# Hashing each head with four wide products instead of six, and the helper engines' work dealt out anew

### What is the reference?

```python
q_bits = (einsum('bhsd,dk->bhsk', q, proj) > 0)      # 6 bits per token
k_bits = (einsum('bhsd,dk->bhsk', k, proj) > 0)
mask = bucket(q_bits)[..., :, None] == bucket(k_bits)[..., None, :]
scores = where(mask, (q @ k.T) / 8, -1e9)
attn = exp(scores - max(scores)); attn /= sum(attn) + 1e-9
x = (attn @ v)                                       # tokens x 512
x = (s * relu(x @ w_in) ** 2 + b) @ w_out            # 512 -> 2048 -> 512
h = x @ w_in2
out = (h * clip(h + 3, 0, 6) / 6) @ w_out2
```

### What does the change do?

The projection's high and low columns are laid side by side in one weight tile, `proj_both`, so one product with the high part of the tokens gives the rows of high·high and low·high together; a second product, with `proj_high`, adds high·low to the former. A window on the tile picks the rows for each half of the tokens. One group of terms stands in the bank from row 0 and the other from row 64: ScalarE copies the second negated to `z_low`, VectorE compares the first with it (a > -b in place of a + b > 0), and GpSimd turns the result to 0, 1 or penalties with a scale and a shift for each row. TensorE's value products wait for the comparison and no longer for the weighing. The read of the second half of the value products moves from ScalarE to VectorE, and the high part of x from ScalarE to GpSimd. VectorE fills the new tables and weight tiles at the start.

```diff
-ZR2 = HD + ZR
+ZR2 = KROW + 4 * BITS
+ZW = KROW + P
...
+        z_low, z_bit = act_raw[0][0:ZR2, 0:HALF], act_raw[1][0:ZR2, 0:HALF]
...
-        def proj_at(w, c):
-            return proj_w[:, w, HD:HD + P] if c == 0 else proj_w[:, w, 0:P]
+        def window(tile, c):
+            return tile[:, KROW:KROW + P] if c == 0 else tile[:, 0:P]
...
+            def weigh_bits(h):                                   # GpSimd
+                pool.wait_ge(z_bit_done, h)
+                if h >= 2:
+                    pool.wait_ge(bits_placed[(h - 1) % 2], all_bits_placed(h - 1))
+                g.tensor_scalar(bits[:], z_bit, bit_scale[0:ZR2], bit_shift[0:ZR2], ALU.mult, ALU.add
+                                ).then_inc(bits_done, 1)
+
+            def x_high(pair):
+                pool.wait_ge(whole_done, pair + 1)
+                whole = even[pair % 2][:].rearrange("r (t p) -> r t p", p=BW)[:, :, 0:P]
+                g.tensor_scalar(x_hi[:, pair_cols(pair)].rearrange("r (t p) -> r t p", p=P), whole, 1.0, 1.0,
+                                ALU.mult, ALU.mult).then_inc(x_hi_done, 1)
...
                 if t == 0 and h % 2 and h >= 5:
+                    x_high((h - 5) // 2)
                     x_low((h - 5) // 2)
...
+                if i == 4:
+                    pool.wait_ge(weigh_done, 16)
+                    weigh_bits(1)
+                if t == 1 and h and h + 1 < NH:
+                    weigh_bits(h + 1)
                 if t == 1 and h:
                     flags(h - 1)
...
+            def hash_low(h):                                     # ScalarE
+                act.wait_ge(z_ready, h + 2)
+                sc.activation(z_low, out_acc[HD:HD + ZR2, 0:HALF], ACT.Copy, scale=-1.0).then_inc(z_low_done, 1)
...
-                if t == 4 and h:
-                    read_products(h - 1, 1)
+                if i == 2:
+                    hash_low(1)
+                if t == 5 and h + 2 < NH:
+                    hash_low(h + 2)
                 if i < NU:
                     exponential(i)
...
-                if t == 5 and h % 2 == 0 and 4 <= h:
-                    x_high((h - 4) // 2)
...
             def hash_bits(h):                                    # VectorE
-                dve.wait_ge(z_ready, h + 2)
+                dve.wait_ge(z_low_done, h)
                 if h >= 2:
-                    dve.wait_ge(bits_placed[(h - 1) % 2], all_bits_placed(h - 1))
-                vec.tensor_scalar(bits[:], out_acc[0:ZR2, 0:HALF], threshold[0:ZR2], weight[0:ZR2],
-                                  ALU.is_gt, ALU.mult).then_inc(bits_done, 1)
+                    dve.wait_ge(bits_done, h - 1)
+                vec.scalar_tensor_tensor(z_bit, out_acc[0:ZR2, 0:HALF], 1.0, z_low, ALU.mult, ALU.is_gt
+                                         ).then_inc(z_bit_done, 1)
+
+            def read_second_half(h):
+                dve.wait_ge(pv_ready, 2 * h + 2)
+                if h % 2 == 0 and h >= 4:
+                    dve.wait_ge(x_lo_done, h // 2 - 1)
+                if h % 2 and h >= 3:
+                    dve.wait_ge(rest_odd, (h // 2) * 16)
+                    dve.wait_ge(odd_moved, (h // 2) * 16)
+                vec.tensor_copy(home(h)[:, OW // 2:OW], out_acc[:, 0:OW // 2]).then_inc(c1_read, 1)
...
+            vec.memset(words(proj_both[:]), 0.0).then_inc(blank_done, 1)
+            vec.memset(words(proj_high[:]), 0.0).then_inc(blank_done, 1)
...
             for c in range(2):
+                vec.memset(bit_scale[c * KROW:(c + 1) * KROW], -PENALTY).then_inc(weigh_done, 1)
+                vec.memset(bit_shift[c * KROW:(c + 1) * KROW], 0.0).then_inc(weigh_done, 1)
+            dve.wait_ge(weigh_done, 4)
...
+            dve.wait_ge(blank_done, 2)
+            for to, part in ((proj_both[:, KROW:], 0), (proj_both[:, KROW + HD:], 1), (proj_high[:, KROW:], 0)):
+                for k in range(2):
+                    vec.tensor_copy(to[0:HD, k * BITS:(k + 1) * BITS], words(proj_w[0:HD, part, 0:BITS])
+                                    ).then_inc(wide_done, 1)
+                    vec.tensor_copy(to[HD:P, (2 + k) * BITS:(3 + k) * BITS],
+                                    words(proj_w[HD:P, part, KROW + BITS:KROW + 2 * BITS])).then_inc(wide_done, 1)
...
+                if t == 4 and h and i < NU:
+                    read_second_half(h - 1)
...
             def hash_products(h):                                # TensorE
                 pe.wait_ge(lo_done, h)
                 if h == 1:
                     pe.wait_ge(first_bits, 4)
+                    pe.wait_ge(wide_done, 12)
                 else:
-                    pe.wait_ge(bits_done, h - 1)
+                    pe.wait_ge(z_bit_done, h - 1)
...
-                    for w, a in ((0, hi), (1, hi), (0, lo)):
-                        m = mm(out_acc[:, 0:HALF], proj_at(w, c), a[h % 2][:, cols], start=n == 0, stop=n == 5)
+                    for w, a in ((proj_both, hi), (proj_high, lo)):
+                        m = mm(out_acc[:, 0:HALF], window(w, c), a[h % 2][:, cols], start=n == 0, stop=n == 3)
...
             def value_products(h, part):
...
-                        pe.wait_ge(bits_done, min(h + 2, NH - 1))
+                        pe.wait_ge(z_bit_done, min(h + 2, NH - 1))
```

More of the change, by code:

```diff
@@ L124, in build @@
         proj_sign = sb("proj_sign", [P, ZR])
-        proj_w = sb("proj_w", [P, 2, HD + P], F32R)
-        threshold = sb("threshold", [P, 1])
-        weight = sb("weight", [P, 1])
+        proj_w = sb("proj_w", [P, 2, P], F32R)
+        proj_both, proj_high = sb("proj_both", [P, ZW], F32R), sb("proj_high", [P, ZW], F32R)
+        threshold = sb("threshold", [ZR, 1])
+        weight = sb("weight", [ZR, 1])
+        bit_scale, bit_shift = sb("bit_scale", [HD, 1]), sb("bit_shift", [HD, 1])
+        z_low, z_bit = act_raw[0][0:ZR2, 0:HALF], act_raw[1][0:ZR2, 0:HALF]
         s_col, b_col = sb("s_col", [P, 1]), sb("b_col", [P, 1])
@@ L145, in build @@
         first_hi, first_lo, first_parts, first_bits = sem("first_hi"), sem("first_lo"), sem("first_parts"), sem("first_bits")
-        z_ready, bits_done = sem("z_ready"), sem("bits_done")
+        z_ready, z_low_done, z_bit_done, bits_done = sem("z_ready"), sem("z_low_done"), sem("z_bit_done"), sem("bits_done")
+        blank_done, wide_done, weigh_done = sem("blank_done"), sem("wide_done"), sem("weigh_done")
         parts_placed, bits_placed = sems(2, "parts_placed"), sems(2, "bits_placed")
@@ L256, in place_bits @@
                     for c in range(2):
-                        at = c * HD + side * KROW
+                        at = c * KROW + side * 2 * BITS
                         sp.dma_start(words(x[rows, side, c * HALF:(c + 1) * HALF]), words(bits[at:at + 2 * BITS])
@@ L688, in _ @@
             vec.memset(proj_sign[HD:P, KROW + BITS:ZR], 1.0).then_inc(signs_done, 1)
[L691 to L694, removed]
+            vec.memset(threshold[:], 0.0).then_inc(rows_done, 1)
+            vec.memset(weight[0:KROW], 1.0).then_inc(rows_done, 1)
+            vec.memset(weight[KROW:ZR], -PENALTY).then_inc(rows_done, 1)
@@ L695, in _ @@
+            dve.wait_ge(rows_done, 3)
+            vec.memset(threshold[0:2 * BITS], -TINY).then_inc(rows_done, 1)
+            vec.memset(threshold[KROW:KROW + BITS], -TINY).then_inc(rows_done, 1)
+            dve.wait_ge(rows_done, 5)
+            vec.memset(threshold[0:BITS], 0.0).then_inc(rows_done, 1)
+            vec.memset(words(proj_both[:]), 0.0).then_inc(blank_done, 1)
+            vec.memset(words(proj_high[:]), 0.0).then_inc(blank_done, 1)
             for c in range(2):
-                vec.memset(threshold[c * HD:c * HD + BITS], 0.0).then_inc(rows_done, 1)
@@ L697, in _ @@
-                vec.memset(threshold[c * HD + KROW:(c + 1) * HD], 0.0).then_inc(rows_done, 1)
-            dve.wait_ge(rows_done, 9)
+                vec.memset(bit_scale[c * KROW:(c + 1) * KROW], -PENALTY).then_inc(weigh_done, 1)
+                vec.memset(bit_shift[c * KROW:(c + 1) * KROW], 0.0).then_inc(weigh_done, 1)
+            dve.wait_ge(weigh_done, 4)
             for c in range(2):
-                vec.memset(threshold[c * HD + KROW:c * HD + KROW + BITS], -TINY).then_inc(rows_done, 1)
+                vec.memset(bit_scale[c * KROW:c * KROW + 3 * BITS], PENALTY).then_inc(weigh_done, 1)
+                vec.memset(bit_shift[c * KROW:c * KROW + 3 * BITS], -PENALTY).then_inc(weigh_done, 1)
@@ new lines, in _ @@
+            dve.wait_ge(weigh_done, 8)
+            for c in range(2):
+                vec.memset(bit_scale[c * KROW:c * KROW + 2 * BITS], -1.0).then_inc(weigh_done, 1)
+                vec.memset(bit_shift[c * KROW:c * KROW + 2 * BITS], 1.0).then_inc(weigh_done, 1)
+            dve.wait_ge(weigh_done, 12)
+            for c in range(2):
+                vec.memset(bit_scale[c * KROW:c * KROW + BITS], 1.0).then_inc(weigh_done, 1)
+                vec.memset(bit_shift[c * KROW:c * KROW + BITS], 0.0).then_inc(weigh_done, 1)
@@ L705, in _ @@
             dve.wait_ge(proj_step, 1)
```

(8 more changed lines are left out.)

### What did one profiled run look like?

The page is one execution under the profiler, slowest core; times in us unless marked ns, Lnnn a source line. Parts: engine busy times, 40 slices in busy tenths (PEclk is TensorE's granted clock), DMA queues, the critical chain, the costliest instruction groups (busy, mean ns, idle before and its releaser), DMA issues.

```text
span 761.5 us, 10764 instructions
## 1 busy us (share of the span) xinstructions
PE 748.1 (98%) x3744; PEld 647.5 (85%) x3744; DVE 354.9 (47%) x508; ACT 425.6 (56%) x784; POOL 416.7 (55%) x385
## 2 busy tenths in 40 slices
PE   5999999999999999999999999999999999999998
PEld 4999999999988888888888888888888888888886
DVE  5888888888884443342324232332222222232222
ACT  3778888888785444454445444454444444444443
POOL 6338679668755686645454545454545454545452
PEclk9999999999999999999999999999999999999999
DMA  6476877877842543232323333323234323342321
GB/s 188 130 194 163 209 179 176 207 177 191 208 106 73 146 116 111 88 107 85 109 92 95 99 102 87 107 90 105 93 102 139 111 87 108 91 158 92 102 70 55
DMA packets 51061, 94.20 MB, mean 124 GB/s; under 512 B 11440, under 2 KB 14464, under 8 KB 51008
## 3 DMA queue, kind: packets, MB, share of 16 engines
q1 hardware_dynamic: 50848, 93.52, 43.8%
q10 hardware_dynamic: 160, 0.01, 0.0%
HBM read 66.07 MB, written 3.24 MB: 91 GB/s over the span
## 4 chain that ended last, share of the span: by engine, by line
PE 97%; DVE 1%; ACT 0%; DMA 0%; issue 0%; ACTq 0%; DVEq 0%
PE ring L873 34%; PE out_acc L856 9%; PE trans L837 9%; PE ring L895 9%; PE trans L895 9%; PE ring L897 8%; PE trans L897 8%; PE ring L825 4%; PE ring L826 4%; PE out_acc L807 2%; DVE neg_max L668 0%; DVE x_qk L720 0%; DMA proj_raw<-in_proj 0%; PE out_acc L792 0%; DVE pt_lo L678 0%
## 5 line engine op out<-in xcount | busy, mean ns | idle before, releaser
L443 POOL TENSOR_TENSOR wo_lo<-w_raw,wo_hi 128x512 fp32r<-128x512 f32 x96 | 126.1, 1313 | 254.4 <-ACT wo_hi L571 254.3
L873 PE MATMUL ring<-x_hi,wi_hi 128*128 128x512 f32 x384 | 149.5, 389 | 0.0
L873 PE MATMUL ring<-x_lo,wi_hi 128*128 128x512 f32 x384 | 149.4, 389 | 0.0
L873 PE MATMUL ring<-x_hi,wi_lo 128*128 128x512 f32 x384 | 149.4, 389 | 0.0
L578 ACT ACTIVATE act_raw<-ring 128x512 f32<-128x512 f32 x96 | 57.4, 598 | 134.7 <-PE ring L873 134.7
L438 POOL TENSOR_TENSOR wi_lo<-w_raw,wi_hi 128x512 fp32r<-128x512 f32 x96 | 124.3, 1295 | 3.5 <-ACT wi_hi L565 3.5
L745 DVE SCALAR_TENSOR_TENSOR act_raw<-act_raw,ring 128x512 f32<-128x512 f32 x48 | 33.0, 688 | 156.3 <-ACT act_raw L578 156.3
L742 DVE SCALAR_TENSOR_TENSOR act_raw<-act_raw,s_col 128x512 f32<-128x512 f32 x48 | 44.7, 930 | 131.3 <-ACT act_raw L578 131.3
L668 DVE TENSOR_REDUCE neg_max<-ring 128x1 f32<-128x768 f32 x96 | 91.5, 953 | 24.3 <-PE ring L826 22.0
L535 ACT ACTIVATE probs<-ring,neg_max 128x768 f32<-128x768 f32 x96 | 87.2, 909 | 26.3 <-DVE neg_max L668 26.3
L678 DVE TENSOR_TENSOR pt_lo<-trans,pt_hi 128x512 fp32r<-128x512 f32 x144 | 94.6, 685 | 13.0 <-ACT pt_hi L543 11.8
(11 more groups left out here) (115 smaller groups left out, 1319.5 us busy)
## 6 DMA issues: line engine op xcount, KB each, us to landing
w_raw<-in_w_in SPq DMA_DIRECT2D x96, 256.0 KB, 2.7
w_raw<-in_w_out SPq DMA_DIRECT2D x96, 256.0 KB, 2.5
raw<-in_qk SPq DMA_DIRECT2D x16, 384.0 KB, 3.5
inv_rows<-inv_dram SPq DMA_DIRECT2D x16, 384.0 KB, 4.4
y_qk<-lo SPq DMA_DIRECT2D x16, 192.0 KB, 4.6
v_raw<-in_v SPq DMA_DIRECT2D x16, 192.0 KB, 3.4
x_qk<-act_hi SPq DMA_DIRECT2D x16, 192.0 KB, 4.1
y_qk<-act_hi SPq DMA_DIRECT2D x16, 192.0 KB, 4.6
```

What stands on the lines that cost most here:

```text
L443: g.tensor_tensor(wo_lo[u % 2][:], w_raw[:, (2 * u + 1) % RW], words(wo_hi[u % 2][:]), ALU.subtract).then_inc(wo_lo_done, 1)
L873: m = mm(hid[u % 2], a[u % 2][:, w], c[:, x], start=n == 0, stop=n == 3 * KT - 1)
```

### How long did it take before?

| | before |
|---|---|
| median of 3 runs | 764.12 us (763.86 to 765.07) |
| profiled execution, its own time | 763.27 us |
| its span in the trace | 761.5 us |
| TensorE busy | 748.1 us, 98% |
| VectorE, ScalarE, GpSimd busy | 354.9, 425.6, 416.7 us |
| hash matmuls after the first head (line 807) | 90, of 384 columns |
| comparison and weighing on VectorE (line 663) | 15, median 670 ns |
| one read of half of the value products by ScalarE (line 552) | 32, median 494 ns |
| high part of x by ScalarE (line 558) | mean 842 ns |

### Faster or slower?

Change in run time: +0.39%.

| | before | changed |
|---|---|---|
| median | 763.79 us (763.28 to 765.07, 8 runs) | 766.61 us (765.46 to 768.68, 8 runs) |
| profiled execution, its own time | 763.27 us | 766.39 us |
| its span in the trace | 761.5 us | 764.7 us |

The ratio is 1.0039, 95% interval 1.0027 to 1.0052: slower by 0.4%, 7 us above the forecast and on its other side.

A forecast was written before the change was run, and what follows sets the result against it. TensorE, busy for 98% of the span, was taken to bound the kernel: 764.1 - 5.2 (saved products) + 0.5 (start fills) + 0.3 (loop stalls) gave about 759.6 us. Predicted 759.5 us, range 758.0 to 761.6.

The forecast's parts named there:

- 0.8 lost: Costs set against the saving: perhaps 0.5 us for fills at the start and 0.3 us for stalls in the loop.
- Step one: Hash products on TensorE: two fewer of six per head, 0.173 us each, give back 0.35 us a head, 5.2 in all.
- Step two: ScalarE's work across the kernel: it loses as much as it gets, so no cost was put on it.
- Step three: VectorE's small fills at the start: they take 1.39 us of idle time and perhaps 0.5 us more before the first matmul.
- The way named to the other side: Value products wait 0.5 us per head for VectorE's late comparison: 7.5 us lost, about 766.5; slower by over 0.2%: 0.06.
- the read fits into VectorE's idle time: Before the row maximum: VectorE's added read of about 0.49 us falls where it sat idle for 1.12 us.

### Why was the prediction wrong?

**The main cause.** Where the hash stands in a head, TensorE does not set the pace, so the products that the change takes out were worth almost nothing, while two pieces of work that it adds stand on the path. With four hash products instead of six and nothing else changed, the kernel before took 763.23 us against 763.96, ratio 0.9994 with an interval of 0.9984 to 1.0003; even with two products it took 762.91. What was added goes by three kernels. The changed kernel without its two costs (its twelve small copies at the start moved to the idle ScalarE, and no ScalarE copy of hash sums ahead of an exponential, so that VectorE compares with zeros) took 761.70 us, 2.0 us less than the 763.70 of the kernel before. With the copy of hash sums it took 762.84, 1.1 us more; with the twelve copies on VectorE as well, which is the change as it stands, 766.61 (the kernel before beside it 763.79), 3.8 us more. Where the forecast had 5.2 us gained and 0.8 lost, 2.0 were gained and 4.9 lost. The traces say the same by place: the first value products come 4.2 us later, and the stretch from them to the last ones is shorter by 1.0 us only. (The terms of the forecast add up to 759.7 and not to 759.6, which changes nothing.)

**Step one, "TensorE is 98% busy, so 30 products fewer give 30 steps of 0.173 us, 5.2 us": this step failed first.** The steps were right: four products took 0.71 us in place of 1.04. But the eight transposes that follow, at the end of a head, include six of the last unit's probabilities, and these wait for a chain that does not hold the hash products: scores, row maximum, exponential. With four products alone the exponential began right behind the row maximum as before, TensorE came 0.35 us earlier, and the transposes took 1.03 us in place of 0.80. The remaining 0.1 us went into the wait at the next transposes, and that wait was there before the change. It is for the exponential of the next head's first unit, whose chain runs through VectorE without a gap: a row maximum (0.96 us), two subtractions for low parts (1.28 us), the comparison of the hash (0.67 us), the next row maximum (0.95 us), and then the exponential (0.90 us). The comparison needs the hash products, but in the kernel before these had ended 1.1 us ahead of it. From the first of these to the transposes it took 4.78 us with six hash products, 4.77 with four and 4.78 with two. The hash products had filled a gap. TensorE's busy share did not show it: with four products its own list of waits between 32 and 240 us names this exponential nowhere. A small sign was in the list of its weight loads, 16 waits of the transposes put down to "issue", 4.5 us in all in the kernel before; that they are for the exponential is read from the kernel's waits and from the times, since the transposes start 0.14 to 0.15 us behind the end of its last instruction in all three. The distance from the first to the last value product says it for the whole loop: 213.1 us with six products, 213.0 with four, 213.0 with two.

**Step two, "ScalarE loses as much as it gets": right in the sum, wrong in the place.** ScalarE was busy for 422.8 us after 425.6. But its new 0.49 us copy stands ahead of the exponential of the head's last unit, on the very chain that TensorE waits for: the exponential began 0.26 us after its row maximum had ended, against 0.04 before, and the transposes took 1.23 us. Put alone into the kernel before, with all six products, that copy cost 4.5 us (768.25 against 763.70). I had expected a slack of about 0.3 us to absorb it, and that was wrong. In the changed kernel the same copy cost less: with four products it began 0.91 us after the first of them, with six 1.24 us.

**Step three, "the fills at the start cost perhaps 0.5 us, on the way to the first matmul": mis-sized, because the small copies behind the first matmuls were left out of the sum.** The first matmul came 0.2 us later (6.33 to 6.53), while VectorE still waited 1.01 us for the projection, so the fills themselves took next to nothing. The twelve copies, which the diff shows behind the first bits and ahead of the first row maximum, took from 10.56 to 15.05 us: about 0.2 us each, and 1.80 and 0.68 us for two that met GpSimd instructions. The first row maximum came 2.9 us late, and the first value products 4.2 us late. After 3.48 us of idle time TensorE's 384-column matmuls kept stepping by 0.32 us until 23.3 us, where the kernel before had come to 0.18 us by 19.4; the page's granted clock is at 90% or more in all slices of both, so that row does not tell the two steps apart, and what the longer steps cost was not measured by itself. The runs of the changed kernel also spread more (765.46 to 768.68, against 762.53 to 763.87 with the copies on ScalarE).

**The way named to the other side, a comparison too late for the value products because VectorE falls behind, did not happen.** The comparison ended 1.1 us ahead of them. That the measured time lies near the 766.5 us named for it is a coincidence; the mechanism is another. That the read fits into VectorE's idle time was right: the row maximum still waited 0.63 us for TensorE.

**What stays open.** The changed kernel without its two costs is 1.7 us shorter between first and last value products than the kernel before with four products alone (211.3 and 213.0). The traces point at its comparison, which takes 0.54 us in place of 0.67 and stands in the chain through VectorE: the chain is 4.64 us in place of 4.78, and about 0.13 us in each of 14 heads would be 1.8 us. No run changed the comparison alone, and none moved the reads alone or put six products into the changed kernel, so this is read from the traces and not tried.

### What carries over to other kernels?

A busy share of 98% does not say that an engine bounds the kernel at the place of the work; before pricing work taken from it, follow the next instruction behind that work back to what releases it, and if that chain does not hold the work, price the saving at the slack, not at the work. Do so for the waits behind it too: here the first left a third of the saving, and the next one left nothing. Cheap and quick is to leave the work out altogether: two products in place of six told in one run that there was nothing to win. Work added to a helper is priced by what stands behind it in that engine's order, and one-time preparation by what waits for it, so it belongs on an engine that is idle at that time.

### What did the runs show of the hardware?

A VectorE copy of 64 x 6 elements takes 0.16 us, one every 0.2 us here; started 0.05 us behind a GpSimd subtraction of 128 x 768 it took 1.80 us, until that one ended. Not every copy beside a GpSimd instruction was held: one that the trace starts 0.07 us behind a GpSimd scaling took 0.17 us, and the next one 0.68 us, until the scaling ended. The same twelve copies on ScalarE took 0.20 to 0.21 us each, one every 0.23 us, from 6.1 to 8.8 us.
